# Attention, a gated mixture and a slot mixture on one core: first weights awaited in two steps, unread products in four gaps, sorted slots in one instruction

### What does this kernel compute?

```python
def reference(**kwargs):
    attn_out = _attn_ref(q, k, v)                  # (4, 8, 576, 64), queries pooled by 2
    x = attn_out.transpose(0, 2, 1, 3).reshape(2304, 512)
    x = _moe_ref(x=x, **moe_kwargs)                # gated mixture of 8 experts
    return _moe2_ref(x=x, **moe2_kwargs)           # slot mixture, 8 experts x 4 slots

def _moe_ref(x, w_gate, w1, w2):                   # the first mixture
    ...                                            # P: 2304 x 8 gate, 8 rounds of balancing
    for e in range(E):
        h = np.maximum(x @ w1[e], 0.0)             # 2304 x 1024
        out += P[:, e:e + 1] * (h @ w2[e])

def _moe2_ref(x, phi, w1, w2):                     # the second mixture
    logits = x @ phi                               # 2304 x 32
    d = exp(logits - logits.max(0)); d /= d.sum(0)     # over tokens
    slot_input = (d.T @ x).reshape(8, 4, 512)
    for e in range(E):
        slot_out[e] = np.maximum(slot_input[e] @ w1[e], 0.0) @ w2[e]
    c = exp(logits - logits.max(1)); c /= c.sum(1)     # over slots
    return c @ slot_out.reshape(32, 512)           # 2304 x 512
```

### What does the change do?

Three edits.

1. In `hidden`, the one wait for both pieces of a unit's split weights is replaced by two: for the first piece ahead of k = 0, for the second ahead of k = 2. It concerns the first tile of each of 144 units (16 in each of 9 blocks).
2. A function `keep_going(bank, groups)` issues, for each group, four products of 32 by 256 columns, side by side in the array, into a bank of PSUM that nobody reads at that time; nobody reads the result. It is called between `parts` and `logits` behind the last block (1 group), between `logits` and `turn_d` (3 groups), ahead of the wait for the scaled slot inputs (1 group), and ahead of the wait for the sorted slots (1 group). It waits for nothing and signals nothing.
3. VectorE's eight copies into `si_own` become one instruction, and the eight of each half into `h2` one each (16 become 2). The own slots of all experts are described by one view with a step that is four elements longer than an expert's part.

```diff
-        def four(i):
+        def four(i, m=4):
 
-            return wring[:, i:i + 4, :] if i < LOW else hring[:, i - LOW:i - LOW + 4, :]
+            return wring[:, i:i + m, :] if i < LOW else hring[:, i - LOW:i - LOW + m, :]
...
+        STEP = DK * SLOTS + PER_E
+        own_slots = h_t[:, 2:4, :, :].rearrange("p u j n -> p (u j n)")[:, 0:E * STEP] \
+            .rearrange("p (e z) -> p e z", z=STEP)[:, :, 0:DK * SLOTS].rearrange("p e (k s) -> p e k s", s=SLOTS)[:, :, :, 0:PER_E]
+
+        def own_middle(u):
+
+            step, at = HB * SLOTS + PER_E, u * FB * SLOTS
+            behind = four(H2_PLACE, 6).rearrange("p k n -> p (k n)")[:, at:at + E * step]
+            return behind.rearrange("p (e z) -> p e z", z=step)[:, :, 0:FB * SLOTS].rearrange("p e (k s) -> p e k s", s=SLOTS)[:, :, :, 0:PER_E]
...
-                if i == 0:
-                    pe.wait_ge(w_low, PIECES * (v + 1))
...
                 for k in range(DK):
+                    if i == 0 and k % 2 == 0:
+                        pe.wait_ge(w_low, PIECES * v + k // 2 + 1)
...
+            def keep_going(bank, groups):
+
+                for g in range(groups):
+                    for c in range(COLS):
+                        pe.matmul(bank[SLOTS * c:SLOTS * (c + 1), 0:BT], stacked4[:, 0:SLOTS], h_t[:, 3, g, 0:BT], start=True, stop=True)
+
             turn(TILES - 1)
             parts(NB - 1, QUADS - 1)
+            keep_going(t_ps[0], 1)
             logits(NB - 1)
+            keep_going(t_ps[0], 3)
             turn_d(NB - 1)
...
             for u in range(UNITS):
                 add_unit(u)
+            keep_going(h_ps[2], 1)
             pe.wait_ge(si_kept, 1)
...
             last.then_inc(si_turned, 1)
+            keep_going(h_ps[2], 1)
             pe.wait_ge(sit_kept, 1)
...
-            for e in range(E):
-                own = slice(e * PER_E, (e + 1) * PER_E)
-                last = dve.tensor_copy(si_own[:, e, :, own], misc[:, 0:DK * SLOTS].rearrange("p (k s) -> p k s", k=DK)[:, :, own])
-            last.then_inc(sit_kept, 1)
+            dve.tensor_copy(own_slots, misc[:, 0:DK * SLOTS].rearrange("p (k e s) -> p e k s", k=DK, e=E)).then_inc(sit_kept, 1)
...
-                for e in range(E):
-                    own = slice(e * PER_E, (e + 1) * PER_E)
-                    last = dve.tensor_scalar(h2[:, e * HB + u * FB:e * HB + (u + 1) * FB, own],
-                                             t_ps[u][:, 0:FB * SLOTS].rearrange("p (j s) -> p j s", s=SLOTS)[:, :, own], 0.0, None, ALU.max)
-                last.then_inc(h2_kept, 1)
+                dve.tensor_scalar(own_middle(u), t_ps[u][:, 0:FB * SLOTS].rearrange("p (j e s) -> p e j s", j=FB, e=E), 0.0, None, ALU.max).then_inc(h2_kept, 1)
```

### What did one profiled run look like?

How to read it: one execution, slowest core, us unless ns; L and a number is a source line. 1 busy time by engine, 2 the same in 40 slices (tenths; PEclk the granted TensorE clock), 3 DMA queues, 4 the chain that set the end, 5 groups by cost and what they waited for, 6 DMA issues and landing times.

```text
span 1734.8 us, 32068 instructions
## 1 busy us (share of the span) xinstructions
PE 1701.8 (98%) x13373; PEld 1311.1 (76%) x13373; DVE 996.7 (57%) x1296; ACT 774.4 (45%) x1150; POOL 417.8 (24%) x319
## 2 busy tenths in 40 slices
PE   9999999999999999999999999999999999999977
PEld 7888888888876877777777777777777777777534
DVE  6777777777754556555555555555555555555301
ACT  4455444444466444444444444454444544444101
POOL 4888888888810000000000000000000000000000
PEclk9999999999999999999999999999999999999989
DMA  9631312222036444444444434444444444464999
GB/s 282 167 83 43 83 43 69 57 46 52 15 130 204 153 150 143 147 147 134 147 148 131 152 134 149 134 145 138 146 146 137 149 133 148 159 210 147 406 429 369
DMA packets 158383, 260.42 MB, mean 150 GB/s; under 512 B 46672, under 2 KB 66000, under 8 KB 154064
## 3 DMA queue, kind: packets, MB, share of 16 engines
q1 hardware_dynamic: 158240, 258.37, 45.2%
HBM read 252.71 MB, written 10.88 MB: 152 GB/s over the span
## 4 chain that ended last, share of the span: by engine, by line
PE 65%; DMA 2%; DVE 1%; ACT 1%; issue 0%; SPq 0%
PE ring L1147 45%; PE ring L1157 7%; PE ring L1169 4%; PE ring L1204 4%; PE ring L1059 1%; DMA wring<-in_moe_w_dram 1%; DMA xraw<-in_moe_w_dram 1%; PE ring L1070 1%; PE ring L1257 1%; DVE w_lo L1457 1%; PE ring L1278 0%; PE ring L1305 0%; ACT w_hi L1351 0%; PE ring L1333 0%; DMA xraw<-c_far 0%
## 5 line engine op out<-in xcount | busy, mean ns | idle before, releaser
L1147 PE MATMUL ring<-w_hi,x_split 128*128 128x512 f32 x2304 | 790.9, 404 | 2.4 <-DVE w_lo L1457 2.4
L1147 PEld LDWEIGHTS ring<-w_hi,x_split 128*128 128x128 f32 x2304 | 432.8, 188 | 114.8 <-issue 25.5
L1147 PE MATMUL ring<-w_lo,x_split 128*128 128x512 f32 x1152 | 450.0, 391 | 0.0
L1457 DVE TENSOR_TENSOR w_lo<-w_raw,w_hi 128x1024 fp32r<-128x1024 f32 x288 | 356.5, 1238 | 149.6 <-ACT w_hi L1351 149.6
L1397 ACT ACTIVATE wring<-ring,pw 128x512 f32<-128x512 f32 x218 | 149.8, 687 | 422.3 <-PE ring L1147 422.3
L1499 DVE COPY h_t<-ring 128x512 f32<-128x512 f32 x288 | 199.0, 691 | 238.7 <-PE ring L1157 238.7
L613 POOL TENSOR_TENSOR acc<-acc,pt 128x576 f32<-128x576 f32 x210 | 297.3, 1416 | 28.1
L1351 ACT ACTIVATE w_hi<-w_raw 128x1024 fp32r<-128x1024 f32 x288 | 302.1, 1049 | 0.0
L1636 POOL TENSOR_TENSOR x_split<-xraw,x_split 128x512 fp32r<-128x512 f32 (+1 forms) x20 | 23.5, 1183 | 974.7 <-ACT x_split L1343 974.7
L535 DVE TENSOR_REDUCE neg_part<-ring 116x2 f32<-116x768 f32 (+1 forms) x240 | 229.2, 958 | 45.2 <-PE ring L316 25.7
L1147 PEld LDWEIGHTS ring<-w_lo,x_split 128*128 128x128 f32 x1152 | 217.5, 189 | 37.8
(11 more groups left out here) (206 smaller groups left out, 1666.8 us busy)
## 6 DMA issues: line engine op xcount, KB each, us to landing
w_raw<-in_moe_w_dram SPq DMA_DIRECT2D x288, 512.0 KB, 3.5
wring<-in_moe_w_dram SPq DMA_DIRECT2D x18, 1024.0 KB, 7.2
wring<-in_moe_w_dram SPq DMA_DIRECT2D x6, 2048.0 KB, 12.8
xraw<-in_moe_w_dram SPq DMA_DIRECT2D x6, 2048.0 KB, 16.9
q_raw<-in_q_dram SPq DMA_DIRECT2D x32, 288.0 KB, 5.8
v_raw<-in_v_dram SPq DMA_DIRECT2D x16, 576.0 KB, 4.7
k_raw<-in_k_dram SPq DMA_DIRECT2D x30, 288.0 KB, 7.3
hring<-in_moe_w_dram SPq DMA_DIRECT2D x3, 2048.0 KB, 19.6
```

Of the source, the lines that this page charges most:

```text
L1147: last = pe.matmul(h_ps[n % 3][:, :], a[:, k, toks], w[:, k, :], start=(k == 0 and m == 0), stop=(k == DK - 1 and m == 2))
L1457: dve.tensor_tensor(w1_lo[v % 2][:, 2 * c:2 * c + 2, :], w1_raw[:, 2 * (p % RAWS):2 * (p % RAWS) + 2, :], w1_hi[v % 2][:, 2 * c:2 * c + 2, ...
```

### How fast was the old version?

| | us |
|---|---|
| median of 3 runs | 1739.67 |
| lowest, highest | 1736.57, 1739.70 |
| the profiled execution, whole | 1736.64 |
| its span, first to last instruction | 1734.8 |

### Did it help?

Run time stayed within half a per cent, down by 0.22%.

| | before | changed |
|---|---|---|
| median, us | 1739.54 (13 runs) | 1734.45 (13 runs) |
| lowest to highest | 1736.41 to 1740.69 | 1733.17 to 1736.15 |
| profiled execution | 1736.64 | 1733.35 |
| its span | 1734.8 | 1731.6 |

The ratio of the times is 0.9978 with a 95% interval of 0.9971 to 0.9985, so the change makes the kernel faster by 0.15 to 0.29%, 3.8 us in the middle. The medians lie 5.1 us apart, the two profiled executions 3.3. The runs of one kernel spread over 3 to 4 us, and neither 5.1 nor 3.3 differs from 3.8 by more than that spread allows.

The account below looks back on a forecast made before the run. TensorE was taken to bound the kernel up to about 1605 us, transfers from there to 1716. Edits 1, 2 and 3 sum to 3.4 + 0.3 + 0 = 3.7 us off the median 1739.67, giving 1736.0, range 1731.5 to 1739.2.

Parts of the forecast that it names:

- two regimes: Up to about 1605 us TensorE sets the pace; from 1605 to 1716 the transfers do, and engine savings only lengthen waits.
- the 2.95 us of TensorE's wait at 1667.99: At the second mixture's experts TensorE waits for a transfer; the forecast took these 2.95 us as time it could give.
- load-to-load reading: At eight tiles, edit 1's saving read from the end of earlier weight loads to the waiting load's start: 3.4 us.
- the product's own idle time: At the same eight tiles, the other reading of edit 1's saving: 0.30 to 0.31 us each, 2.4 us in all.
- the 0.41 at each of seven places: Fifth tile of blocks 2 to 8: the first product's weight load would start 0.41 us sooner, 2.9 us together.
- 0.3 us at the end: Behind the last block: edit 2 holds the clock, experts' first loads leave earlier, transfers gain 0.3 us, between 0 and 0.7.
- dip behind that load: From 1636 to 1638 transfers carry 360 GB/s against 429, read as the experts' first loads issued late, 0.3 us.
- Rival B: Tiles gain only 2.4 us, nothing at the end: clock falls anyway or the dip is longer rows; 1737.3 us, chance 0.25.
- A: The forecast itself: load-to-load gain in the tiles and the clock held behind them; 1736.0 us, chance 0.55.
- C: Transfers from 1605 to 1615 recover much of 1.4 us missing there; gain 5.1 us, time 1734.6, chance 0.09.
- D: Each added wait in 144 units exposes a weight load, up to 0.20 us each; net 25 us slower, 1765, chance 0.05.
- E: At the eight places the first piece is unready or another wait takes over; 0 to 1 us left, 1739.2, chance 0.06.

Follow-up runs that it names:

- e1: The kernel before with edit 1 alone (two waits for a unit's split weights); ratio to the kernel before 0.9980.
- e3: The kernel before with edit 3 alone (24 VectorE instructions become 3); ratio to the kernel before 1.0004.
- e7: The changed kernel with 5 more groups of unread products ahead of the wait for the sorted slots; ratio to the kernel before 0.9987.
- e8: The changed kernel with 16 more groups of unread products ahead of the wait for the sorted slots; ratio to the kernel before 0.9992.
- e5: The kernel before with the wait in two steps at only nine of the 144 units; ratio to the kernel before 0.9980.
- e6: The changed kernel with 864 satisfied waits for the split weights added; ratio to the kernel before 0.9975.
- e2: The kernel before with edit 2 alone (six groups of unread products); ratio to the kernel before 0.9994.
- e9: The changed kernel with unread products ahead of and behind the last gate product of the attention, one group each; ratio to the kernel before 0.9985.
- e4: The changed kernel without edit 2, so edits 1 and 3; ratio to the kernel before 0.9982.

### Why was the prediction right, point by point?

The forecast was 1736.0 with a range of 1731.5 to 1739.2; the median is 1734.45, and every run of the changed kernel lies in the range. The chances had faster by more than 0.2% at 0.50. The ratio's 0.9978 falls on that side, but its interval (0.9971 to 0.9985) reaches across the bound, so the runs do not decide it. The range was 7.7 us wide for a gain of 3.8, and that the median lies in it says little; what follows goes by the mechanism.

**What bounds the kernel.** Right for what is saved. The two regimes are in e1 (saved in the tiles, arrives at the end) and in e3 and the changed kernel (saved behind the tiles, no gain that shows). It was too generous for what is added: it read the 2.95 us of TensorE's wait at 1667.99 as room to give, and e7's 3.85 us of delay cost up to 1.1, e8's 6.9 cost 3.35, both through a late load and both with such waits still there.

**Edit 1, 3.4 us.** The mechanism was right, the size off by 0.2. It is 3.1 to 3.2 in every trace with the edit (B - A is 1047.09 to 1047.15 in the nine of them in the table). The load-to-load reading was the good one and the product's own idle time, 2.4, the poor one. The term that was mis-sized is the 0.41 at each of seven places. It took the load to start at the end of the loads before it, and it starts 0.04 behind. The tiles measure 0.37 to 0.38 there and 0.51 at the eighth place, 3.14 together; the remaining 0.03 are spread over the other tiles. The gain is at the listed places and nowhere else (e5), and the next wait that was looked for did not come.

**The added waits, 0.** Right, now with the row that was missing (e6).

**Edit 2, 0.3 us at the end.** The clock among the slot products was right, 1.00, and so was the issue time, the first experts' load 5.2 us earlier where 5 were forecast. The dip behind that load was read rightly too: it goes when the load comes in time, in eight traces of eight. The 0.3 us at the end are neither shown nor excluded. D - B is 113.53 with the edit and 113.43 without, in e2 113.42, and between executions it moves by more than that for other reasons. Rival B's reason for the dip (longer rows) is out; its other half, nothing at the end, is as possible as A's 0.3. About half of the third gap stayed open, and filling the fourth did not keep the clock up in the experts' products.

The Trainium skill ("TensorE: Matmul & The Clock Gate", section "Part 1: The HAM clock gate") says that the number of products run at the low clock differs between runs of one kernel, and speaks of a kernel's start there. No kernel here has two traces, so this is not tested as it stands. What the traces show is near it: where the code of the stretch is the same and the gaps are unfilled, the clock fell in four traces of five.

**Edit 3, 0.** Right within what can be told: the trace shows the wait it turned into, and e3 at 1.0004 shows no gain. Each merged instruction takes 0.29 us, so it brought 0.45 us of VectorE's time, inside the bounds given.

**What the forecast left out.** The forecast went by the profiled execution and added the difference to the median. That difference is no constant. The spread has at least two parts of its own, the clock near 508 (1.5 to 2.5 us, in three of twelve traces) and the length of the train (113.2 to 114.8 us without e8). The median came 1.5 lower than forecast while the sum was 0.5 too high against the traces (3.7 for 3.2 to 3.3). To that extent the hit is luck: the mechanism carries 3.2 us, the ratio says 3.8 and the medians 5.1, and which part of the rest is scatter the runs do not tell.

**The rivals.** C, a shorter train, has no trace. D is refuted by e6. E is refuted by e5. What happened is A, in the traces at its lower end, with the 0.3 us of edit 2 open.

### What carries over to other kernels?

Where an engine waits once for a whole that arrives in pieces, look in the list of waits how many times it really stood: here eight of 144, and the saving can be read before the edit, as the time between the end of the weight load before and the start of the one that waited, which was nearer here than the product's own idle time (0.41 and 0.30 for the 0.37 that came). A satisfied wait on TensorE's list was free here, so splitting a wait has no price to weigh. In a stage that the transfers fill, faster engines brought nothing that could be measured; an earlier start of the transfers did, and then the whole train has to be fed, not its first load. A slower engine is another matter there: look for the load that it releases, since that load came late in e7 and e8 while the engine still had long waits elsewhere.

### What did the runs show of the hardware?

- 864 satisfied waits on TensorE, ahead of 128 by 128 weight loads that run under the product before, cost less than 0.05 us together.
- One VectorE copy of 128 by 128 elements with a four-part pattern out of PSUM takes 0.29 us, eight copies of a part of it 0.74.
- The granted clock can fall to 0.50 in a stretch in which TensorE is listed as busy all the time (509 to 512 in e9). Over 505 to 515 it fell in three of the twelve traces of the table and not in the others. Filling the idle 0.44 us ahead of it, with 0.30 us left idle behind the fill, did not prevent it in the one execution that was looked at.
- Unread products in the first two gaps behind the tiles went with a clock of 1.00 through the slot products in nine traces of nine. Further on the same means did not hold it: with the third and fourth gap filled it fell around the experts' first products in six of the nine, in e7 among the unread products themselves (0.58 over 4 us).
- The same train of 44 MB of transfers took 113.2 to 114.8 us between executions, e8 left out. A late load accounts for about 0.7 us of it in e7; in e4 and e9 no cause was seen.
